# Gated linear attention, soft mixture of experts and an ELU layer in one kernel: the running sum in fp32r parts, logits from turned x, and work moved between engines

### Which function is being tuned?

```python
f = 1.0 / (1.0 + np.exp(-f_logit))                  # (4, 8, 768, 48)
for t in range(S):                                  # attention, S = 768
    state = f[:, :, t, :, None] * state + np.einsum('bhd,bhe->bhde', k[:, :, t], v[:, :, t])
    y[:, :, t] = np.einsum('bhd,bhde->bhe', q[:, :, t], state)
x = y.transpose(0, 2, 1, 3).reshape(3072, 384)
logits = x @ phi                                    # (3072, 32): 8 experts, 4 slots each
d = softmax of logits over tokens; slot_input = d.T @ x
slot_out[e] = relu(slot_input[e] @ w1[e]) @ w2[e]
c = softmax of logits over slots;  x = c @ slot_out
h = x @ w_in                                        # (3072, 2048)
out = elu(h) @ w_out                                # (3072, 384)
```

### What was edited?

The softplus is written twice, once rounded to fp32r (p_hi) and once in fp32; Pool subtracts the two (p_lo, fp32r), and the running sum adds products with both. Logits come from turned x as the stationary side, three matmuls per chunk, with no turn of their own. In TensorE's loop some waits go, and others move. The combine weights are turned by fp32r matmuls at other places in the order, and kept by VectorE and ScalarE. The low part of w_out is taken on Pool alone.

```diff
@@ gpsimd
+            def trailing_p(m):
+                pool.wait_ge(p_done, m + 1)
+                if m >= 2:
+                    pool.wait_ge(sum_done, m - 1)
+                alone()
+                pool.tensor_tensor(flat(p_lo[m % 2]), flat(f_ring[m % 2]), flat(p_hi[m % 2]).bitcast(F32),
+                                   ALU.subtract).then_inc(p_low, 1)
+                splits[0] += 1
...
             for n in range(N):
...
+                last_row(n)
+                if n == 2:
+                    trailing_p(2)
                 if n - 3 in staged:
                     move_x(n - 3)
+                if n >= 4 and n % 2 == 0 and n // 2 + 1 < NP:
+                    trailing_p(n // 2 + 1)
...
-            pool.wait_ge(so_done, EG)
-            for i in (2, 3):
+            for i in range(4):
                 pool.wait_ge(wh_done, i + 1)
...
+                if i == 2:
+                    pool.wait_ge(so_done, EG)
+                rows = slice(4 * i % 8, 4 * i % 8 + 4)
+                pool.tensor_tensor(w_lo[i // 2][:, rows, :], w_raw[:, 4 * i:4 * i + 4, :],
+                                   w_hi[:, 4 * i:4 * i + 4, :].bitcast(F32), ALU.subtract).then_inc(wl_done, 1)
@@ scalar
-                act.activation(flat(p_ring[m % 2]), f, ACT.Ln, bias=1.0).then_inc(p_done, 1)
+                act.activation(flat(p_hi[m % 2]), f, ACT.Ln, bias=1.0).then_inc(p_high, 1)
+                act.wait_ge(p_high, m + 1)
+                act.activation(f, f, ACT.Ln, bias=1.0).then_inc(p_done, 1)
...
+            for i in (4, 5):
+                act.wait_ge(c_turned, i + 1)
+                act.activation(c_t[:, BANK * i:BANK * i + BANK], half[C_BANK[i]], ACT.Copy).then_inc(c_kept_a, 1)
@@ vector
             keep_so(0)
-            for i in range(2, N * P // BANK):
-                keep_c(i)
             keep_so(1)
-            for i in range(2):
-                dve.wait_ge(wh_done, i + 1)
-                dve.tensor_tensor(w_lo[0][:, 4 * i:4 * i + 4, :], w_raw[:, 4 * i:4 * i + 4, :],
-                                  w_hi[:, 4 * i:4 * i + 4, :].bitcast(F32), ALU.subtract).then_inc(wl_first, 1)
+            keep_c(2)
+            keep_c(3)
@@ tensor
             def running_sum(j, i):
-                p = p_ring[i][:].rearrange("p h (j d) -> p j h d", j=2)
-                for half in range(2):
-                    last = pe.matmul(ps_l[half].rearrange("p (h d) -> p h d", h=H),
-                                     sub(later, half)[:, j, P * half:P * half + P],
-                                     sub(p, half)[:, j], start=j == 0, stop=j == 1)
+                for k, part in enumerate((p_hi[i], p_lo[i])):
+                    p = part[:].rearrange("p h (j d) -> p j h d", j=2)
+                    for to in range(2):
+                        last = pe.matmul(ps_l[to].rearrange("p (h d) -> p h d", h=H),
+                                         sub(later, to)[:, j, P * to:P * to + P], sub(p, to)[:, j],
+                                         start=j == 0 and k == 0, stop=j == 1 and k == 1)
...
-            def slots_by_token():
+            def slots(r):
                 for i in range(KC):
-                    for j in range(GR):
-                        last = pe.matmul(ps_lt[NS * j:NS * j + NS], phi_sb[:, i, :], xt_sb[j][:, i, :],
-                                         start=i == 0, stop=i == KC - 1)
-                last.then_inc(lt_done, 1)
-
-            def turn_logits(t):
-                pe.transpose(ps_lg, t[:], ident[:]).then_inc(lg_done, 1)
+                    last = pe.matmul(ps_lg[:, NS * r:NS * r + NS], xt_sb[r % 2][:, i, :], phi_sb[:, i, :],
+                                     start=i == 0, stop=i == KC - 1)
+                if r == GR - 1:
+                    last.then_inc(lg_done, 1)
...
-                wait(q_ready, n + 1)
+                if first:
+                    wait(q_ready, n + 1)
                 wait(k_ready, n + 1)
                 if not first:
-                    wait(a_masked, n)
-                    wait(added, n)
+                    wait(state_ready, n)
...
                     turn_k(r + 1)
+                pair = r // 2
+                if r % 2 == 0:
+                    wait(p_low, 2 * four + pair + 3)
+                    wait(rise_done, 4 * four + 2 * pair + 4)
+                running_sum(r % 2, pair)
                 if not first:
                     wait(x_kept, n)
-                grouped = looped or n > GR
-                if r == 1 and grouped:
-                    wait(xt_kept, 4 * four)
-                    slots_by_token()
-                if r == 2 and grouped:
-                    wait(lt_kept, four)
-                    turn_logits(lt_sb[0])
-                pair = r // 2
-                if r % 2 == 0:
-                    wait(p_done, 2 * four + pair + 3)
-                    wait(rise_done, 4 * four + 2 * pair + 4)
-                running_sum(r % 2, pair)
...
-                if not first:
-                    wait(state_ready, n)
+                if looped or n >= 2:
+                    if r == 2 and (looped or n > GR):
+                        wait(mx_kept, four)
+                        wait(lg_kept, four)
+                    slots((r + 2) % GR)
                 wait(middle_ready, n + 1)
...
             def turn_c(i):
-                if i >= 2:
-                    pe.wait_ge(c_kept, i - 1)
                 for t in range(4):
-                    last = pe.transpose(half[i % 2][:, P * t:P * t + P],
-                                        stack[:, 4 * i + t, :, :].rearrange("p a s -> p (a s)").bitcast(F32), ident[:])
+                    last = pe.matmul(half[C_BANK[i]][:, P * t:P * t + P],
+                                     stack[:, 4 * i + t, :, :].rearrange("p a s -> p (a s)"), ident_r[:],
+                                     start=True, stop=True)
...
             turn_so(0)
-            for i in range(2, N // 4):
-                turn_c(i)
...
             second_layer(1)
+            pe.wait_ge(c_kept, 2)
+            turn_c(2)
             turn_so(1)
+            pe.wait_ge(so_t_kept, 1)
+            turn_c(3)
...
             last.then_inc(g_done, 1)
+            pe.wait_ge(c_kept, 3)
+            turn_c(4)
+            turn_c(5)
```

More of the change, by code:

```diff
@@ L59, in build @@
     TG = 32
+    C_BANK = (0, 1, 1, 2, 1, 3)
     assert C % 2 == 0 and (N - HEAD - 1) % GR == 0 and H * D == DM and E * KC == N and NS == 32 and SUB == PAIR
@@ L113, in build @@
         x_now = [place(f"x_now{i}", [P, DM], at=at) for i in range(2)]
-        lt_sb = [place("lt_sb0", [P, P], at=[x_at + (N - 1) * DM * 4])]
         w1_sb = place("w1_sb", [P, E * KC, F1], at=[w1a_at])
+        at = [w1a_at + (N - 2) * F1 * 4]
+        p_lo = [place(f"p_lo{i}", [P, H, 2 * D], F32R, at=at) for i in range(2)]
+        ones_later = place("ones_later", [P, 2, 2 * P], at=at)
+        assert at[0] <= w1a_at + N * F1 * 4
         at = [w_in_at]
         f_ring = [place(f"f_ring{i}", [P, H, 2 * D], at=at) for i in range(2)]
-        p_ring = [place(f"p_ring{i}", [P, H, 2 * D], at=at) for i in range(2)]
+        p_hi = [place(f"p_hi{i}", [P, H, 2 * D], F32R, at=at) for i in range(2)]
         fall = [place(f"fall{i}", [P, H, D], at=at) for i in range(2)]
@@ L132, in build @@
         ring["v"] = [place(f"v_ring{i}", [P, H, D], at=at) for i in range(VR)]
-        later = place("later", [P, 2, 2 * P], at=at)
+        later = place("later", [P, 2, 2 * P], F32R, at=at)
         mask64 = place("mask64", [P, SUB], at=at)
@@ L137, in build @@
         k_t = place("k_t", [P, HP, P], at=at)
-        lt_sb += [place("lt_sb1", [P, P], at=list(at))]
         a_sb = place("a_sb", [P, 2, HP, SUB], at=at)
         corner = place("corner", [P, P], at=list(at))
-        xt_sb = [place(f"xt_sb{i}", [P, KC, P], at=at) for i in range(GR)]
+        xt_sb = [place(f"xt_sb{i}", [P, KC, P], at=at) for i in range(2)]
         assert at[0] <= nc.sbuf_usable_end, at[0] - nc.sbuf_usable_end
@@ L169, in build @@
         select = place("select", [P, 6, NS], F32R, at=at)
+        ident_r = place("ident_r", [P, P], F32R, at=at)
         assert at[0] <= nc.sbuf_usable_end, at[0] - nc.sbuf_usable_end
@@ L208, in build @@
         ps_xt = bank[0][:, 0:DM].rearrange("p (i t) -> p i t", i=KC)
-        ps_lt = xy_bank[:, HP * D:HP * D + P]
         ps_lg = xy_bank[:, BANK + HP * D:BANK + HP * D + P]
@@ L234, in build @@
         later_ok, mask_ok = sem("later_ok"), sem("mask_ok")
-        clamped, e_done, p_done = sem("clamped"), sem("e_done"), sem("p_done")
+        clamped, e_done, p_done, p_high, p_low = (sem("clamped"), sem("e_done"), sem("p_done"), sem("p_high"),
+                                                  sem("p_low"))
         sum_done, fall_done, rise_done = sem("sum_done"), sem("fall_done"), sem("rise_done")
@@ L244, in build @@
         x_kept, xt_done, xt_kept = sem("x_kept"), sem("xt_done"), sem("xt_kept")
-        lt_done, lt_kept = sem("lt_done"), sem("lt_kept")
         lg_done, lg_kept = sem("lg_done"), sem("lg_kept")
```

(130 more changed lines are left out.)

### What does the profiler show before the change?

One profiled execution on the slowest core, in us unless ns is written; L12 is line 12 of the kernel. 1 busy time (PEld: TensorE's weight loads), 2 busy tenths in 40 slices (PEclk: granted clock), 3 DMA queues, 4 the chain that ended last, 5 costly groups with the idle time before them and its releaser, 6 DMA issues.

```text
span 445.4 us, 12546 instructions
## 1 busy us (share of the span) xinstructions
PE 402.0 (90%) x5208; PEld 338.9 (76%) x5208; DVE 286.0 (64%) x543; ACT 204.9 (46%) x373; POOL 41.6 (9%) x57
## 2 busy tenths in 40 slices
PE   0788879999999959996799999999999999999995
PEld 0456657777777733342789999999999999999995
DVE  6535535656655535325997777777787777777772
ACT  3645535565644311105655544454455454555451
POOL 2311212222222000000330000000000000000000
PEclk9989989999999987999699999999999999999999
DMA  9699968999896699990000020010010001001002
GB/s 190 140 224 231 259 163 185 261 236 238 197 239 162 228 422 415 380 374 8 1 1 1 0 72 0 2 71 0 0 71 0 0 0 71 0 0 71 2 0 72
DMA packets 101565, 55.54 MB, mean 125 GB/s; under 512 B 90400, under 2 KB 95520, under 8 KB 100640
## 3 DMA queue, kind: packets, MB, share of 16 engines
q1 hardware_dynamic: 76576, 50.44, 38.4%
q10 hardware_dynamic: 24960, 4.72, 5.4%
HBM read 50.38 MB, written 4.72 MB: 124 GB/s over the span
## 4 chain that ended last, share of the span: by engine, by line
PE 87%; DVE 4%; issue 4%; ACT 3%; ACTq 0%; DVEq 0%
PE bank L1233 8%; PE xy_bank L1233 8%; PE bank L1234 7%; PE bank L1235 7%; PE xy_bank L1235 7%; PE xy_bank L1234 7%; PE bank L924 6%; PE xy_bank L972 5%; PE xy_bank L963 3%; PE bank L932 3%; PE pair_bank L945 3%; PE bank L980 3%; PE pair_bank L953 3%; PE bank L937 3%; PE bank L1212 2%
## 5 line engine op out<-in xcount | busy, mean ns | idle before, releaser
L875 DVE TENSOR_SCALAR g_e<-g_e 128x512 f32<-128x512 f32 x96 | 46.8, 488 | 44.8 <-ACT g_e L593 44.8
L1233 PE MATMUL bank<-w_hi,g_hi 128*128 128x384 f32 x192 | 65.3, 340 | 3.7 <-DVE g_lo L885 3.7
L885 DVE TENSOR_TENSOR g_lo<-g_sb,g_hi 128x512 fp32r<-128x512 f32 x96 | 65.5, 682 | 0.1
L1234 PE MATMUL bank<-w_lo,g_hi 128*128 128x384 f32 x192 | 65.5, 341 | 0.0
L1233 PE MATMUL xy_bank<-w_hi,g_hi 128*128 128x384 f32 x192 | 65.1, 339 | 0.0
L1235 PE MATMUL bank<-w_hi,g_lo 128*128 128x384 f32 x192 | 64.7, 337 | 0.0
L1235 PE MATMUL xy_bank<-w_hi,g_lo 128*128 128x384 f32 x192 | 64.6, 336 | 0.0
L1234 PE MATMUL xy_bank<-w_lo,g_hi 128*128 128x384 f32 x192 | 64.5, 336 | 0.0
L597 ACT ACTIVATE g_hi<-g_sb 128x512 fp32r<-128x512 f32 x96 | 60.1, 626 | 4.6 <-DVE g_sb L880 4.6
L593 ACT ACTIVATE g_e<-bank 128x512 f32<-128x512 f32 x48 | 28.6, 599 | 55.1 <-PE bank L1212 55.1
L593 ACT ACTIVATE g_e<-pair_bank 128x512 f32<-128x512 f32 x48 | 28.7, 597 | 47.9 <-PE pair_bank L1212 47.9
(11 more groups left out here) (155 smaller groups left out, 630.3 us busy)
## 6 DMA issues: line engine op xcount, KB each, us to landing
w_sb<-in_moe_w_dram SPq DMA_DIRECT2D x24, 512.0 KB, 5.5
w_sb<-in_moe_w_dram SPq DMA_DIRECT2D x16, 384.0 KB, 5.5
w_sb<-in_moe_w_dram SPq DMA_DIRECT2D x4, 1536.0 KB, 11.3
f_ring<-in_f_logit_dram SPq DMA_DIRECT2D x12, 384.0 KB, 5.2
v_ring<-in_v_dram ACTq DMA_DIRECT2D x24, 192.0 KB, 3.9
q_ring<-in_q_dram SPq DMA_DIRECT2D x24, 192.0 KB, 4.2
k_ring<-in_k_dram SPq DMA_DIRECT2D x24, 192.0 KB, 4.2
out_dram<-o_sb SPq DMA_DIRECT2D x6, 768.0 KB, 3.5
```

The costliest lines, as they stand in the source:

```text
L875: dve.tensor_scalar(g_e[r][:], g_e[r][:], -1.0, 0.0, ALU.add, ALU.min).then_inc(low_done, 1)
L885: dve.tensor_tensor(g_lo[r][:], g_sb[r][:], g_hi[r][:].bitcast(F32), ALU.subtract).then_inc(lo_done, 1)
L1233: pe.matmul(o, hi, w_hi[:, fc, :], start=fc == 0, stop=False)
L1234: pe.matmul(o, hi, w_lo[fc // (FC2 // 2)][:, fc % (FC2 // 2), :], start=False, stop=False)
```

### How long did it take before?

| what | value |
|---|---|
| median of 3 executions | 448.82 us (447.64 to 453.45) |
| profiled execution, its own time | 447.19 us |
| its span, mean granted TensorE clock | 445.4 us, 0.976 |
| TensorE (PE) busy | 402.0 us, 90% |
| VectorE (DVE) busy | 286.0 us, 64% |
| ScalarE (ACT) busy | 204.9 us, 46% |
| Pool busy | 41.6 us, 9% |
| mean busy share of the DMA engines, 100 to 150 us | 0.86 |
| logits by token (L986) | 144 matmuls, 5.5 us busy |

### What happened to the run time?

The edit cost 1.8% of the run time.

The changed kernel takes 459.3 us (median, 456.5 to 460.1) against 450.5 us of the kernel before: a ratio of 1.018, with a 95% interval of 1.010 to 1.027. It is slower. Executions come in a faster and a slower state, and the ratios here compare fast ones alone, so a ratio can differ from that of the medians beside it. The profiled execution took 459.15 us, its span 457.4 us at a mean granted clock of 0.945 (0.976 before).

The account below looks back on a forecast made before the run. The prediction took TensorE to bound the kernel up to about 157 us, then a chain of small steps and a TensorE-filled main loop. Sum: 448.8 + 3 (loop) - 6 (tail) - 3 (overlap), about 443 us, range 433 to 451.

Parts of the forecast that it names:

- the chunk loop to lose 3 us: Chunk loop: 11 us gained by the sum, less 5 for logits, less 9 for waiting on Pool, about 3 us lost.
- the price of the wait: Chunk loop: TensorE waits for Pool's low part of p 0.7 to 0.9 us in each pair, about 9 us.
- the 2.25 read from the kernel before: Chunk loop: values end at 127.69 us, the next sum starts at 129.94; set against 3.0 us for Pool's path.
- The second way of the prediction: Chunk loop: Pool's subtraction slower beside VectorE, each even chunk waits 1.8 us, kernel 454 us; no chance of its own given.
- The start of the loop: Prologue: one logarithm and one subtraction more, but shorter sums, about 0.
- The gain of the sum: Chunk loop: running sum as fp32r parts instead of fp32 gains 0.45 to 0.5 us a chunk, 11 us.
- The price of the logits by chunk: Chunk loop: three 128-wide weight sets a chunk instead of one turn in four cost 0.2 us a chunk, 5 us.
- The tail: After the chunk loop: turning c, VectorE's split of w_out and the token-turned logits leave the path, 6 us gained.
- Some overlap of Pool's wait with other gaps, another 3 us: Chunk loop: part of the waiting for Pool coincides with other gaps, 3 us gained.

### Why was the prediction wrong?

The prediction said 443 us, range 433 to 451; the kernel takes 459.3 us against 450.5 before. It expected the chunk loop to lose 3 us, and in the profiled executions the loop's last values came 15.1 us later.

**The main cause.** The split is Pool's subtraction that makes p_lo, and TensorE's sum for every second chunk needs it. In Pool's fixed order it stood behind the copy of the last row of the decays and the move of the x of the chunk just ended. So TensorE waited for VectorE's copy of x, Pool's move and Pool's split: 13.2 us in eight waits between 28 and 176 us. With the split put first on Pool, and nothing else changed, that wait is zero and the kernel takes 442.7 us. With the split ahead of the move of x alone it takes 446.7; with the order kept, but a second buffer for the rows, so that no copy of a row waits for the transfer of the decays, 455.9.

**The step that failed: the price of the wait, "0.7 to 0.9 us of waiting in each pair of chunks, about 9 us".** That the split would follow the move of x and make TensorE wait was right; what it costs was not, in two ways.

The first is the length of a wait. The parts were sized well (copy 0.56, move 0.50, split 1.81 against an estimated 1.75), but the sum starts 3.6 us behind the chunk's end and not 3.0, since four handovers lie between. On the other side, TensorE comes to the sum after 1.9 us and not the 2.25 read from the kernel before. Both errors fall on the difference, so a wait is 1.65 us on average (1.25 to 2.03), twice the forecast.

The second was put at nothing: behind most of the waits TensorE also worked at half its clock. Nine chunks in the middle of the loop, in the changed kernel and then with the split first, show it (us, busy PE, PEld, DVE, ACT, POOL, then the granted clock, the DMA share and GB/s):

```profile
76.94:137.12 60.18, 51.95 (x1363) 46.89 (x1358) 33.29 (x71) 31.67 (x58) 27.65 (x23) 0.89 0.82 196
78.14:124.83 46.69, 45.81 (x1363) 40.87 (x1358) 34.93 (x71) 31.47 (x57) 21.61 (x22) 1.00 0.99 243
```

The same 1363 matmuls keep TensorE busy for 51.95 us instead of 45.81, and it idles for 8.23 us instead of 0.88. So of the 13.5 us that these chunks lose, 7.4 are waiting and 6.1 are the same work done slower. One wait close up, 1.73 us long, ended at 118.95:

```profile
118.90:121.00 2.10, 2.05 (x13) 1.79 (x13) 1.24 (x3) 0.92 (x2) 1.95 (x1) 0.76 0.59 144
121.00:124.00 3.00, 3.00 (x82) 2.98 (x85) 0.12 (x1) 1.99 (x3) 0.00 (x0) 0.50 1.21 272
124.00:126.00 2.00, 2.00 (x63) 1.88 (x56) 0.94 (x3) 0.00 (x0) 0.51 (x1) 0.50 1.13 269
...
128.00:130.00 2.00, 2.00 (x68) 1.96 (x68) 0.13 (x1) 1.79 (x5) 0.85 (x1) 1.00 0.92 179
```

That chunk took 8.5 us (x copied at 115.40 and at 123.88), where a chunk with such a wait but the full clock took 6.8 and one with neither 5.0. The mean granted clock from 20 to 60, 60 to 100 and 100 to 150 us is 0.83, 0.87 and 0.90 (0.96, 0.96 and 1.00 before); with the split first it is 1.00 again from 100 to 150 us, though TensorE's program is the same.

The second way of the prediction, a wait of 1.8 us in each pair and 454 us in all, has the length of the wait nearly right; its reason, a split that VectorE slows, is not what happened, since the split took 1.8 us in nearly all of its executions. That the number came near was luck.

**The transfer of the decays counts for little here.** Pool idles up to 4.5 us in front of copies of the row that wait for it, but in six of the eight waits that copy had ended before VectorE had copied x, which the move needed anyway. The second buffer for the rows took this wait away and left the ratio to the kernel before at 1.019.

**The start of the loop, put at "about 0", cost 2.6 us.** The first sum starts at 13.36 us instead of 10.17, and the x of the third chunk is copied at 41.51 instead of 38.87. With the split first it is still 41.01, so this does not come from Pool's order in the loop. From there to the last values the profiled executions take 133.4 us in the changed kernel, 119.1 with the split first and 120.9 before: the split's place costs 14.3 us, and the rest of the change gains 1.8.

**The gain of the sum, put at 11 us, was oversized.** On the chain a sum takes 0.55 to 0.62 us instead of 0.84. In nine chunks at full clock, with the fp32 sum put back a chunk takes 0.30 us longer than with the parts and the split first, which would be about 7 us over 24 chunks. **The price of the logits by chunk, put at 5 us, was oversized too:** with the fp32 sum put back, logits and moved waits together cost 0.09 us a chunk, some 2 us. That the two together come near the forecast, 5 us gained against 6, is luck: the errors cancel.

**The tail, put at 6 us, gave 4.5 us** from the last values to the main loop's first exponential (50.5 to 46.0 us). Of this 1.4 us was given back by the end. On the chain behind that exponential stand two of VectorE's passes that last over 3.3 us while Pool splits a piece of w_out, where the kernel before has one; so that split, moved to Pool, is not wholly beside the path.

**"Some overlap of Pool's wait with other gaps, another 3 us" had no row behind it,** but there was overlap, and more of it. From the third chunk's copy of x to the last values TensorE idles for 14.5 us in the changed kernel, 11.9 of them in waits for p_lo, and for 8.0 us with the split first, where there is no such wait. So some 5 us of other gaps went away, in these two executions.

The change was worth having with the split in the right place: with the split first it beats the kernel before by 1.3% (0.3 to 2.3%).

### What carries over to other kernels?

An engine works its list in order, as Pool did here, so a new piece of work inherits every wait ahead of it in that list: ask not how long the piece takes but what the instruction before it waits for, and put work whose input is ready early ahead of work that closes the current step. Where a forecast rests on the difference of two paths, 3.0 against 2.25 us, an error of a few tenths on each side doubles it; count every handover, and take the other path's length as it is after the change. A wait of TensorE can cost more than its length: here 7.4 us of waiting came with 6.1 us of slower work. The test is cheap: move the piece within its engine's list, with nothing else touched.

### What did the runs show of the hardware?

TensorE fell to the half level of its clock, 1.2 of 2.4 GHz, behind waits of some two microseconds and less: five of the eight waits for p_lo between 28 and 176 us were followed by a stretch at a granted clock of 0.50, three were not. One such stretch lasted from 121 to 126 us, behind a wait of 1.73 us that had ended at 118.95 and with the engine busy since; a wait of 1.63 us had ended at 107.11, with no fall behind it. The values of a chunk took 1.92 us in the slow stretch and 1.11 in the next chunk. With the waits taken away by the split's place alone, the clock stayed at 1.00 from 100 to 150 us.

Pool's subtraction of 768 columns took 1.81 us, of 1536 columns 3.48 us. The Trainium skill, GPSIMD Engine Reference, section 3.1, gives 4497 ns for 2048 fp32 columns of a two-input operation, from which an estimate for 768 is 1.69 us; the trace agrees within a tenth.

Pool can hold VectorE up. In the main loop's first group VectorE's pass over g_e took 3.33 us instead of 0.42 while Pool split a piece of w_out (subtracted its rounded copy from it). The changed kernel, Pool and then VectorE in order of time:

```profile
226.52 3.47 POOL L504 TENSOR_TENSOR w_lo<-w_raw,w_hi 128x1536 fp32r<-128x1536 f32 x1 [4.18 <-ACT w_hi L603]
```

```profile
224.92 0.42 DVE L903 TENSOR_SCALAR g_e<-g_e 128x512 f32<-128x512 f32 x1
...
226.96 3.33 DVE L903 TENSOR_SCALAR g_e<-g_e 128x512 f32<-128x512 f32 x1 [0.30 <-ACT g_e L622]
```

VectorE's pass starts inside Pool's instruction, which ends at 229.99, and ends 0.30 us behind it. The Trainium skill, SBUF — State Buffer, section "Who interferes with whom", says that VectorE's tensor_scalar can run in a mode that takes the pair of ports shared with Pool, and that whoever issues first has the pair for the whole instruction while the other is blocked. The trace agrees by its times; no row says in which mode the pass ran.
